# A threshold search cut into 6 rounds of 32 thresholds in place of 5 rounds of 64

## The edit

The search goes by 6 rounds of 32 thresholds (5 bits each) in place of 5 rounds of 64 (6 bits each); both give 30 bits. A comparison is then of 112x256 elements a half in place of 112x512, and a count's weights have 32 columns in place of 64. There are 42 rounds in all in place of 35. As each round takes three down steps, 18 of the 24 steps lie in the rounds and 6 behind them, in place of 15 and 9. Of these 6, three lie between the matmul at `s_az` and those at `s_z`, as before, and three between `s_z` and the next phase's first count, in place of six. `turn(u, 1)` moves from behind step 19 to behind step 18, that is from behind the `s_z` matmuls to ahead of them.

```diff
-BITS, ROUNDS = 6, 5
+BITS, ROUNDS = 5, 6
 NT = 1 << BITS
...
                 pe.wait_ge(s_az, phase + 1)
                 pe.matmul(psum[0:TP, BANK_AZ, 0:2 * CH * E], ones_bf[0:TP], az[0:TP].rearrange("p t c e -> p (t c e)"),
                           start=True, stop=True).then_inc(s_azc, 1)
-                for s in range(3 * ROUNDS, 3 * ROUNDS + 3):
-                    down_nth(u, s)
+                down_nth(u, 18)
+                if u < NU - 1:
+                    turn(u, 1)
+                down_nth(u, 19)
+                down_nth(u, 20)
                 pe.wait_ge(s_z, phase + 1)
                 pe.matmul(psum[0:TP, BANK_RANK, 0:CH], tri_bf[0:TP], tied_bf[0:TP], start=True, stop=False)
                 pe.matmul(psum[0:TP, BANK_RANK, 0:CH], ones_bf[0:TP], tied_prior[0:TP], start=False, stop=True).then_inc(s_zr, 1)
-                for s in range(3 * ROUNDS + 3, 24):
+                for s in range(21, 24):
                     down_nth(u, s)
-                    if u < NU - 1 and s == 19:
-                        turn(u, 1)
                     if u == NU - 1 and s == 22:
                         turn(u, 0)
             turn(NU - 1, 1)
```

## The computation

```python
def _moe_ref(x, w_in, w_out):
    r = np.maximum(x @ w_in, 0.0)
    return (r * r @ w_out).astype(np.float32)

def _moe2_ref(x, w_gate, w1, w2):
    N, D = x.shape                      # 1792, 768
    E = w_gate.shape[1]                 # 8
    cap = N // E                        # 224
    order = np.argsort(-(x @ w_gate).flatten())
    assigned = -np.ones(N, dtype=np.int64)
    counts = np.zeros(E, dtype=np.int64)
    for idx in order:
        tok, e = (int(idx) // E, int(idx) % E)
        if assigned[tok] >= 0 or counts[e] >= cap:
            continue
        assigned[tok] = e
        counts[e] += 1
        if (assigned >= 0).all():
            break
    out = np.zeros((N, D), dtype=np.float32)
    for e in range(E):
        mask = assigned == e
        out[mask] = np.maximum(x[mask] @ w1[e], 0.0) @ w2[e]
    return out
```

## Where the time went without the edit

| | |
|---|---|
| median of 3 runs | 1137.75 us |
| the profiled execution's own time | 1137.1 us |
| its span in the profile | 1135.4 us |
| TensorE matmul busy | 1050.7 us, 93% |
| TensorE weight load busy | 851.1 us, 75% |
| VectorE busy | 837.5 us, 74% |
| mean granted TensorE clock | 0.978 of full speed |
| chain that ended last | TensorE 69%, of the span 19% at L1429 (the down steps) and 2% at L1478 (the counts) |

### One profiled run, no edit

How to read it: one execution, slowest core, us unless ns; L and a number is a source line. 1 busy time by engine, 2 the same in 40 slices (tenths; PEclk the granted TensorE clock), 3 DMA queues, 4 the chain that set the end, 5 groups by cost and what they waited for, 6 DMA issues and landing times.

```text
span 1135.4 us, 25083 instructions
## 1 busy us (share of the span) xinstructions
PE 1050.7 (93%) x9564; PEld 851.1 (75%) x9564; DVE 837.5 (74%) x1674; ACT 626.8 (55%) x996; POOL 213.0 (19%) x346
## 2 busy tenths in 40 slices
PE   4998799999979999999998999999986699999997
PEld 2443344444439899999998999999985688888885
DVE  2999899999995866665575666566666798989971
ACT  3987599998965433333352101111522687878872
POOL 2543344455440000000000000000002121222201
PEclk9999899999999999999998999999996899999999
DMA  3751111112006000000230000003347167767401
GB/s 76 182 156 49 39 57 51 49 57 58 24 17 223 2 2 2 1 2 1 98 127 25 2 25 26 26 26 137 109 151 247 64 252 265 270 258 264 165 14 49
DMA packets 56994, 103.50 MB, mean 91 GB/s; under 512 B 6224, under 2 KB 34640, under 8 KB 56912
## 3 DMA queue, kind: packets, MB, share of 16 engines
q1 hardware_dynamic: 54352, 91.33, 23.9%
q0 software_dynamic: 2560, 11.01, 3.2%
HBM read 91.32 MB, written 11.01 MB: 90 GB/s over the span
## 4 chain that ended last, share of the span: by engine, by line
PE 69%; DVE 12%; issue 7%; ACT 7%; DMA 1%; POOL 1%; DVEq 0%; ACTq 0%; SPq 0%; POOLq 0%
PE psum L1429 19%; PE psum L1362 18%; PE psum L1561 7%; PE psum L1547 6%; PE psum L1299 5%; PE psum L1311 4%; PE psum L1320 4%; DVE arena L890 2%; DVE arena L1220 2%; ACT arena L736 2%; PE psum L1478 2%; DVE arena L1214 2%; ACT arena L613 2%; DVE arena L857 1%; DVE arena L885 1%
## 5 line engine op out<-in xcount | busy, mean ns | idle before, releaser
L1429 PE MATMUL psum<-arena 128*128 128x224 f16 x2304 | 234.4, 260 | 0.0
L1362 PE MATMUL psum<-arena 128*128 128x224 f16 x2304 | 223.7, 259 | 0.0
L1362 PEld LDWEIGHTS psum<-arena 128*128 128x128 f16 x2304 | 220.0, 98 | 2.9 <-issue 1.7
L1429 PEld LDWEIGHTS psum<-arena 128*128 128x128 f16 x2304 | 217.1, 98 | 2.0 <-issue 0.4
L495 POOL TENSOR_SCALAR arena<-arena 112x448 f32<-112x448 f32 x192 | 122.3, 650 | 173.1 <-DVE arena L880 173.1
L613 ACT ACTIVATE arena<-arena 112x448 f32<-112x448 f32 x192 | 143.7, 752 | 4.3 <-DVE arena L892 4.0
L1320 PEld LDWEIGHTS psum<-arena 112*112 112x112 f32 x768 | 74.3, 135 | 87.2 <-POOL arena L495 54.1
L1547 PE MATMUL psum<-arena 128*128 128x224 f16 x1152 | 116.9, 266 | 13.6 <-DVE arena L1239 12.1
L1561 PE MATMUL psum<-arena 128*112 128x384 f16 x768 | 127.1, 326 | 0.4 <-issue 0.4
L1547 PEld LDWEIGHTS psum<-arena 128*128 128x128 f16 x1152 | 113.0, 100 | 17.6 <-issue 13.7
L1220 DVE SCALAR_TENSOR_TENSOR arena<-arena 128x1536 f16<-128x1536 f16 (+1 forms) x64 | 112.2, 1814 | 14.4 <-ACT arena L736 14.1
(11 more groups left out here) (215 smaller groups left out, 1172.6 us busy)
## 6 DMA issues: line engine op xcount, KB each, us to landing
arena<-moe_w SPq DMA_DIRECT2D x16, 3072.0 KB, 12.8
arena<-moe_w_out SPq DMA_DIRECT2D x32, 384.0 KB, 3.8
arena<-moe_w_in SPq DMA_DIRECT2D x16, 384.0 KB, 5.1
arena<-q SPq DMA_DIRECT2D x24, 224.0 KB, 2.9
arena<-k SPq DMA_DIRECT2D x24, 224.0 KB, 3.1
arena<-v SPq DMA_DIRECT2D x24, 224.0 KB, 2.6
y_rows<-arena SPq DMA_DIRECT2D x16, 336.0 KB, 3.2
arena<-y_rows,arena POOLq DMA_INDIRECT x16, 4.6
```

Of the source, the lines that this page charges most:

```text
L1362: last = pe.matmul(out, w_split[:, f, z, k * 128:(k + 1) * 128], x[u % 2][:, k, :], start=(k == 0 and m == 0), stop=(k == KD - 1 and m == 2))
L1429: last = pe.matmul(out, w_split[:, k, z, m * 128:(m + 1) * 128], g[u][:, k, :], start=(k == 0 and j == 0 and (0 < u < NU - 1 or m % 2 == 0 ...
```

## Expected

TensorE was taken to bound the assignment, with VectorE in its shadow. Rounds -3.5 us, boundary waits +2.5 us and an earlier first count -0.5 us summed to -1.5 us, about 1136.2 us, range 1132.0 to 1142.0 us.

## On the chip

New time over old: 1.0104, so slower.

The changed kernel takes 1149.76 us (median of 5 runs, 1148.31 to 1151.38) against 1137.59 us before: 12.2 us slower. Over all fifteen executions on record of the changed kernel (median 1149.05 us) the ratio is 1.0104, with a 95% interval of 1.0093 to 1.0115, which is 10.6 to 13.1 us. Forecast was 1136.2 us, in a range of 1132.0 to 1142.0 us.

The account below looks back on a forecast made before the run.

Parts of the forecast that it names:

- the price of a round: In the assignment's rounds: a 64-wide round adds about 0.70 us to its three down steps, a 32-wide one about 0.5 us.
- VectorE works in the shadow of TensorE during the rounds: During the assignment: TensorE runs down steps and counts back to back as the bound, a round lasting 4.17 us on it.
- a 32-wide count is about 0.2 us cheaper: In each round's count: weight loads come about 18 ns apart with 32 columns, against 31 ns with 64.
- The 112-column point: Weight-load pitch of about 52 ns at 112 columns, used with 31 ns at 64 to extend to about 18 ns at 32.
- a phase pays six rounds of about 0.5 us: Per phase: 6 x 0.5 = 3.0 us in place of 5 x 0.70 = 3.5 us, so -3.5 us over 7 phases.
- TensorE waits some 0.4 us at each of 6 boundaries: Between phases: TensorE arrives after 7.65 us, the comparisons' halves are ready at 7.9 and 8.25 us; +2.5 us in all.
- the very first count comes 0.5 us sooner: At the assignment's first count: it starts about 0.5 us sooner behind a shorter comparison, -0.5 us.
- the moved turn costs the same: Around the phase boundary: the moved turn costs the same where it now stands, adding nothing to the sum.
- The slower side: In the counts: 16 dependent pairs cost the same 0.70 us at 32 columns; about 1145 us, slower by over 0.2% at 0.22.

## Afterwards

### Why the prediction was wrong

The main cause is a matmul that the diff changes without showing it. In every round TensorE sums the satisfied thresholds with one small matmul of NT + 1 rows: 65 before, 33 after. It stands between down steps of 128 rows. With 65 rows it holds about 0.01 us in the chain of waits. With 33 rows its weight load no longer follows the steps' loads at once (0.18 us of idle ahead of it), it holds 0.14 us in the chain, and the two steps behind it take 2.41 us in place of 2.32: 0.22 us a round, over 42 rounds up to 9.2 us. With the 65 rows put back by zeros and all else kept, the changed kernel went from 1149.76 to 1140.29 us. The kernel before with 64 rows in place of 65 (and the sum's weights from another tile) went from 1137.43 to 1145.36 us.

The step of the prediction that failed is the price of a round. It let only the count change and took the round's other pieces, the sum's matmul among them, as they stood in a trace in which that matmul had 65 rows. The same step also made the narrow count too cheap.

Point by point:

- That VectorE works in the shadow of TensorE during the rounds: right, but for the edges of a phase. The first count of a phase waits for the comparisons in the changed kernel, as forecast. Behind the last round, the matmul at `s_az`, with which TensorE begins to settle the phase, waited 0.17 us for VectorE in each phase of the kernel before, 0.19 us in the changed kernel with 65 rows, and not at all in the kernels with 33 and 64 rows. So there a slow sum costs less: from the last count of a phase to the next phase's first, 33 rows took 12.16 us and 65 rows 12.06. This is why the stage shows 0.20 us a sum and not 0.22.
- That a 32-wide count is about 0.2 us cheaper: wrong in size. It fell from 0.60 to 0.49 us. The pitch of its weight loads went from 31 to 24.5 ns ((0.46 - 0.093) / 15), where a straight line through 64 and 112 columns had given 18. The 112-column point came from another stream, whose matmuls have 8 to 120 moving columns where a count's have 8. So the 32-wide round without the row effect adds 0.62 us to its three steps and not 0.5. 42 x 0.62 = 26.0 us stand against 35 x 0.73 = 25.6 us: the rounds about break even, where -3.5 us was forecast. The Trainium skill, "TensorE: Matmul & The Clock Gate", section "Back-to-back issue gap", gives an issue floor of about 25 ns for matmuls of 1 to 64 moving columns; the count's 24.5 ns agrees with it. No run has a narrower count to show it as a floor, and it is none for every stream: in the trace of before, 128 matmuls with 32 weight columns and 8 moving ones, which write to four quarters of PSUM in turn, have weight loads 8 ns apart ((1.17 - 0.109) / 127).
- That a phase pays six rounds of about 0.5 us: this is the step that failed, by both terms above. With the sum at 33 rows a round adds 0.84 us to its three steps (4.29 - 3.45).
- That TensorE waits some 0.4 us at each of 6 boundaries, +2.5 us: right, and for the reason given. The trace shows about 0.45 us each. With one down step moved from a phase's first round to ahead of the next first count, the wait went away and the kernel with 65 rows went from 1140.29 to 1136.92 us; 0.47 us a phase is 2.8 us of these 3.4, and the medians scatter by more than the rest.
- That the very first count comes 0.5 us sooner: wrong. In the trace of before VectorE's comparisons for it had ended at 613.2 us, and it began at 615.0, behind a down step and a turn; so TensorE's own order set its start, not the comparison. Its start at 615.4 us after the change lies within what the other traces show (613.9 to 617.0).
- That the moved turn costs the same: right; its loads take 0.45 us in either place.
- The slower side was put down to a count that would not shrink, 1145 us. The count did shrink, if by half of what was expected, and most of the loss sat in another instruction.

The sum as measured, over the stage from the first count to the last ranks matmul: 243.2 us after against 231.5 us before, +11.7 us. With 65 rows it is 234.9 us, so the rows are 8.3 us (0.20 us each over 42). With the step moved as well it is 232.1 us, so the boundary waits are 2.8 us. The 0.6 us that remain are about what the rounds leave (0.5 by the sum above). For this stage -1.0 us was forecast (-3.5 + 2.5). Of the 12.7 us between, the rows are 8.3, the rounds' price 4.1 (0.6 in place of -3.5) and the boundaries 0.3.

What stays open: the counts, whose outputs have 64 or 32 rows (their weights have as many columns), have 0.18 us of idle ahead of their weight loads too, in all kernels, and the step behind a count takes 1.26 us and not 1.15. No run changed the columns of a matmul alone. But the trace of before speaks for the same effect by columns: matmuls of 112 rows and 112 columns follow the down steps without idle, and a stream of 128 rows and 32 columns in the same number type as its neighbours has the idle:

```profile
449.93 4.22 PEld L1362 LDWEIGHTS psum<-arena 128*128 128x128 f16 x44
454.34 0.71 PEld L1373 LDWEIGHTS psum<-arena 128*32 128x32 f16 x32 [0.18 <-issue]
...
706.99 0.19 PEld L1429 LDWEIGHTS psum<-arena 128*128 128x128 f16 x2
707.18 0.13 PEld L1505 LDWEIGHTS psum<-arena 112*112 112x112 bf16 x1
```

### What to carry to other kernels

When a size constant changes, list each matmul whose row or column count hangs on it, the one-column ones too, and look up in the trace whether its weight load follows its neighbours' without idle. Here a small matmul in a stream of full ones cost more with 64 rows than with 65, so its price did not follow its work. If a matmul drops to 64 rows or fewer between steps of 128 and TensorE is the bound, try padding it with zero rows: here, from 33 to 65, that was worth 9.5 us by the medians and 8.3 us in the stage, for one more memset. And do not extend a pitch that shrinks with columns below the smallest size that a row shows.

### What the runs showed of the hardware that was not expected

- A matmul of 64 or 33 rows and 112 columns among matmuls of 128 rows took 208 ns in the profile, its weight load 123 ns with 0.18 us of idle ahead; one of 65 rows took 168 ns, its load 130 ns with no idle. The exposed difference was 0.20 us each in two pairs of kernels (8.3 us over 42, 6.95 us over 35).
- 16 pairs of weight load and 8-column matmul take 0.60 us with 64 weight columns and 0.49 us with 32: half the columns saved 18% of the time.
- Weights of 32 columns and all 128 rows, behind weights of 128 columns of the same type, had the same 0.18 us of idle ahead of their load in the trace of the kernel before.
